# Attention with rotation, then a convolution-gated MLP: rotation spread over pairs of slots, other order of sums, splits of w_out on VectorE

### Which function is being tuned?

```python
def rotate(x):
    x1, x2 = (x[..., :half], x[..., half:])
    return np.concatenate([x1 * cos - x2 * sin, x1 * sin + x2 * cos], axis=-1)
scores = scale * np.matmul(rotate(q), rotate(k).transpose(0, 1, 3, 2))
scores = scores - np.max(scores, axis=-1, keepdims=True)
attn = np.exp(scores)
attn = attn / (np.sum(attn, axis=-1, keepdims=True) + 1e-09)
x = heads_side_by_side(np.matmul(attn, v))           # [4, 576, 512]
h = np.maximum(x @ w_in, 0.0)                        # w_in [512, 1024]
# conv_out: 3 taps along the sequence, one filter per column of h
gate = 1.0 / (1.0 + np.exp(-conv_out))
y = h * gate @ w_out                                 # w_out [1024, 512]
```

### Which lines change?

Tables say in which slots each rotation product, load and weight split stands; most of their entries change. The four splits of w_out move from GpSimd to VectorE, and so do seven of the sine products (one was there before). The values are cut at key block 3 instead of 5. MLP jobs are listed per pair of slots, and output jobs move a little. On VectorE and ScalarE the small operations of a pair stand in another order. y is stored one slot after its job instead of four.

```diff
-    VALUES = ((0, 5), (5, KB))
+    VALUES = ((0, 3), (3, KB))
-    STAGE = [(H_, 0), (O_, 0, 0), (H_, 1), (O_, 0, 1), (H_, 2), (O_, 1, 0), (H_, 3), (O_, 1, 1), (H_, 4), None,
-             (H_, 5), (O_, 2, 0), (H_, 6), (O_, 2, 1), (H_, 7), (O_, 3, 0), None, (O_, 3, 1)]
+    JOBS = [((H_, 0),), ((H_, 1), (O_, 0, 0), (O_, 0, 1)), ((H_, 2), (O_, 1, 0)), ((H_, 3), (O_, 1, 1)),
+            ((H_, 4),), ((H_, 5), (O_, 2, 0)), ((H_, 6), (O_, 2, 1)), ((H_, 7), (O_, 3, 0), (O_, 3, 1)), (),
+            ((H_, 0), (O_, 0, 0)), ((H_, 1), (O_, 0, 1)), ((H_, 2), (O_, 1, 0)), ((H_, 3),),
+            ((H_, 4), (O_, 1, 1)), ((H_, 5), (O_, 2, 0)), ((H_, 6), (O_, 2, 1)), ((H_, 7), (O_, 3, 0)),
+            ((O_, 3, 1),)]
...
-        WEIGHTS_AT = [14, 18, 22, 26, 36, 40, 44, 48]
-        FIRST_WEIGHTS_LOW = WEIGHTS_AT[:KD]
-        WEIGHTS_LOADED_AT = [11, 12, 13, 15, 16, 17, 18, 20]
-        FIRST_VALUES_LOADED_AT = [6, 10]
-        FIRST_LOADS_AT = [None, None, 0, 5]
-
-        COS_AT = [(29, 29), (31, 32), (39, 39), (45, 45)]
-        ADD_AT = [(30, 31), (34, 35), (42, 44), (48, 49)]
-        FIRST_COS_AT = [None, (0, 1), (5, 6), (9, 10)]
-        FIRST_ADD_AT = [None, (2, 3), (7, 8), (12, 13)]
-        FIRST_SIN_AT = [None, None, (3, 4), (8, 9)]
+        WEIGHTS_AT = [14, 21, 22, 24, 37, 42, 45, 49]
+        WEIGHTS_LOADED_AT = [6, 9, 10, 14, 16, 17, 19, 25]
+        FIRST_VALUES_LOADED_AT = [0, 14]
+        FIRST_LOADS_AT = [None, None, 0, 6]
+
+        COS_AT = [(27, 28), (34, 35), (37, 40), (44, 46)]
+        ADD_AT = [(30, 31), (36, 37), (42, 43), (49, 49)]
+        FIRST_COS_AT = [None, (1, 1), (4, 6), (9, 9)]
+        FIRST_ADD_AT = [None, (3, 3), (6, 8), (11, 12)]
+        FIRST_SIN_AT = [None, None, (3, 7), (8, 10)]
+        RAW_AT, SWAPPED_AT = [24, 32, 32, 37], [22, 31, 36, 44]
+        SIN_ON_VECTOR = [(0, 1), (0, 5), (1, 6), (1, 7), (2, 6), (2, 7), (3, 6), (3, 7)]
...
-                done = finished_output(s - 4)
+                done = finished_output(s - 0)
...
+            def times_sin(b, j):
+                dve.wait_ge(xs_in[j], 16 * (b + 1))
...
+                nc.vector.tensor_tensor(w, w, sin_t[:, :], ALU.mult).then_inc(sin_by_vector, 1)
...
+                for c in range(2 * KD):
+                    if WEIGHTS_AT[c] in (s - 2, s - 2 + 1):
+                        weights_low(c)
...
-            def weights_low(c):
-                _, raw, hi, lo = weight_chunk(c)
-                pool.wait_ge(w_hi_done, c + 1)
-                nc.gpsimd.tensor_tensor(lo, raw, hi.bitcast(F32), ALU.subtract).then_inc(w_split, 1)
```

More of the change, by code:

```diff
@@ L50, in rope_attention_conv_gated_mlp @@
     H_, O_ = "hidden", "output"
-    STAGE = [(H_, 0), (O_, 0, 0), (H_, 1), (O_, 0, 1), (H_, 2), (O_, 1, 0), (H_, 3), (O_, 1, 1), (H_, 4), None,
-             (H_, 5), (O_, 2, 0), (H_, 6), (O_, 2, 1), (H_, 7), (O_, 3, 0), None, (O_, 3, 1)]
-    assert len(STAGE) == STEPS and MLP0 % 2 == 0 and END % 2 == 0
+    JOBS = [((H_, 0),), ((H_, 1), (O_, 0, 0), (O_, 0, 1)), ((H_, 2), (O_, 1, 0)), ((H_, 3), (O_, 1, 1)),
[3 more added lines that the diff above has]
+            ((O_, 3, 1),)]
+    assert len(JOBS) == STEPS and MLP0 % 2 == 0 and END % 2 == 0
     ctx = ExitStack()
@@ L102, in rope_attention_conv_gated_mlp @@
         exchanged = [sem("exchanged_even"), sem("exchanged_odd")]
-        w_hi_done, w_in_split, w_split = sem("w_hi_done"), sem("w_in_split"), sem("w_split")
-        cos_done, sin_done, sin_first, rotated = sem("cos_done"), sem("sin_done"), sem("sin_first"), sem("rotated")
+        w_hi_done, w_in_split, w_out_split = sem("w_hi_done"), sem("w_in_split"), sem("w_out_split")
+        cos_done, sin_done, sin_by_vector, rotated = sem("cos_done"), sem("sin_done"), sem("sin_by_vector"), sem("rotated")
         scores, maxima, exps = sem("scores"), sem("maxima"), sem("exps")
@@ L156, in stretch_closed_at, with jobs @@
             return what[0] if what is not None and what[1] == len(VALUES) - 1 else None
-        def unit_at(s):
[L160 to L170, removed]
+        def jobs(s):
+            i, at = divmod((s - MLP0) // 2, STEPS)
+            if s % 2 == 1 or i < 0:
+                return []
+            g = 2 * i + (at >= STEPS // 2)
+            return [(g, job) if job[0] == H_ else (g - 1, job) for job in JOBS[at]
+                    if (g < STAGES if job[0] == H_ else 0 < g <= STAGES)]
+        def unit_at(s):
+            for g, job in jobs(s):
+                if job[0] == H_:
+                    return NF * g + job[1]
+            return None
         def finished_output(s):
-            what = output_at(s)
-            return None if what is None or what[2] == 0 else what[:2]
+            for g, job in jobs(s - 1):
+                if job[0] == O_ and job[2] == 1:
+                    return g, job[1]
+            return None
         def output_bank(g, d):
@@ L230, in sins_before @@
         def sins_before(g):
-            return g - (g > 1)
+            return sum(divmod(r, H) not in SIN_ON_VECTOR for r in range(g))
         def alone(engine):
@@ L301, in _ @@
                     for p in range(PAIRS):
-                        if r == SPLIT + TB * (p + 1):
+                        if r == RAW_AT[p]:
                             sp.wait_ge(scores, SLOTS * (b - 1) + SPLIT + TB * (p + 1))
@@ L305, in _ @@
                                 load_raw(b, j)
-                        at = SPLIT + TB if p == 0 else ADD_AT[p - 1][1] + 1
-                        if r == at:
+                        if r == SWAPPED_AT[p]:
                             for j in (2 * p, 2 * p + 1):
@@ L375, in output_step @@
                     if ND * g + d == 0:
-                        pe.wait_ge(w_split, KD)
+                        pe.wait_ge(w_out_split, KD)
                     elif g < STAGES - 1 or d < 2:
@@ L395, in _ @@
             for s in range(0, END, 2):
-                for r in (s, s + 1):
-                    if r < N_SLOTS:
-                        score(r)
+                if s < N_SLOTS:
+                    score(s)
+                if s + 1 < N_SLOTS:
+                    score(s + 1)
                 values = values_at(s)
@@ L401, in _ @@
                     times_v(*values)
[L402 to L408, removed]
+                m = unit_at(s)
+                if m is not None:
+                    hidden_unit(*divmod(m, NF))
+                for g, job in jobs(s):
+                    if job[0] == O_:
+                        output_step(g, job[1], job[2])
         @block.scalar
@@ L463, in u_high @@
                 if m == NF:
-                    act.wait_ge(w_split, KD)
+                    act.wait_ge(w_out_split, KD)
                 if m >= 2 * NF and m % NF == 0:
@@ L484, in _ @@
                     copy_y(*done)
[L485 to L494, removed]
+                k = stretch_ending(s - SHIFT)
+                if k is not None:
+                    exp_shift(k)
+                if s < N_SLOTS:
+                    exp_tile(s)
                 k = stretch_closed_at(s)
@@ L497, in _ @@
                     x_high(k)
+                if s + 1 < N_SLOTS:
+                    exp_tile(s + 1)
+                m = unit_at(s)
                 if m is not None:
                     relu(m)
-                    first_tap(m)
[L501 to L505, removed]
+                k = stretch_ending(s + 1 - SHIFT)
+                if k is not None:
+                    exp_shift(k)
+                m = unit_at(s - 2)
+                if m is not None:
+                    gate(m)
+                if s + 1 in WEIGHTS_AT:
+                    weights_high(WEIGHTS_AT.index(s + 1))
+                m = unit_at(s)
+                if m is not None:
+                    first_tap(m)
+                m = unit_at(s - 2)
+                if m is not None:
+                    u_high(m)
+                if s in WEIGHTS_AT:
+                    weights_high(WEIGHTS_AT.index(s))
         @block.vector
@@ L519, in times_cos @@
                     nc.vector.tensor_tensor(x, x, cos_t[:, :], ALU.mult).then_inc(cos_done, 1)
+            def times_sin(b, j):
+                dve.wait_ge(xs_in[j], 16 * (b + 1))
+                if (b, j) == SIN_ON_VECTOR[0]:
+                    dve.wait_ge(sin_in, 16)
+                w = xs_of(b, j)
+                nc.vector.tensor_tensor(w, w, sin_t[:, :], ALU.mult).then_inc(sin_by_vector, 1)
             def rope_add(b, j):
@@ L523, in rope_add @@
                 dve.wait_ge(cos_done, g + 1)
-                if g == 1:
-                    dve.wait_ge(sin_first, 1)
+                if (b, j) in SIN_ON_VECTOR:
+                    dve.wait_ge(sin_by_vector, SIN_ON_VECTOR.index((b, j)) + 1)
                 else:
@@ L580, in apply_gate, with weights_low @@
                                                op1=ALU.mult).then_inc(gated, 1)
-            def first_weights_low(c):
+            def weights_low(c):
                 _, raw, hi, lo = weight_chunk(c)
                 dve.wait_ge(w_hi_done, c + 1)
```

(60 more changed lines are left out.)

### What did one profiled run look like?

The page is one execution under the profiler, slowest core; times in us unless marked ns, Lnnn a source line. Parts: engine busy times, 40 slices in busy tenths (PEclk is TensorE's granted clock), DMA queues, the critical chain, the costliest instruction groups (busy, mean ns, idle before and its releaser), DMA issues.

```text
span 484.8 us, 15400 instructions
## 1 busy us (share of the span) xinstructions
PE 411.7 (85%) x6144; PEld 320.1 (66%) x6144; DVE 392.3 (81%) x649; ACT 289.4 (60%) x937; POOL 350.9 (72%) x527
## 2 busy tenths in 40 slices
PE   0656766968759998898899988997999999999987
PEld 0112333746528786786768776885778788999987
DVE  4789998899887799999787999899787978754630
ACT  1556763665657675666566765675566876544541
POOL 3377789998897688988796688987776877832210
PEclk9999986888879999999899999999999999999999
DMA  8065664510401163422312435412302223300001
GB/s 311 32 215 162 223 205 146 180 38 29 148 3 52 40 216 100 148 94 64 122 54 63 141 134 159 163 52 60 115 16 64 63 64 89 108 14 18 26 26 49
DMA packets 26232, 48.56 MB, mean 100 GB/s; under 512 B 8496, under 2 KB 12592, under 8 KB 26160
## 3 DMA queue, kind: packets, MB, share of 16 engines
q1 hardware_dynamic: 26160, 47.58, 30.2%
HBM read 42.55 MB, written 4.72 MB: 97 GB/s over the span
## 4 chain that ended last, share of the span: by engine, by line
PE 54%; DVE 21%; POOL 11%; issue 7%; ACT 3%; DMA 2%; SPq 1%; POOLq 0%; DVEq 0%; ACTq 0%
PE banks L346 11%; PE banks L327 9%; PE banks L367 7%; PE banks L389 6%; PE banks L390 5%; PE banks L391 5%; DVE stats L538 5%; PE banks L368 5%; POOL P L667 5%; PE banks L369 5%; DVE conv L570 4%; DVE turned L560 3%; POOL xs L640 3%; ACT P L418 2%; POOL wo_lo L679 2%
## 5 line engine op out<-in xcount | busy, mean ns | idle before, releaser
L667 POOL TENSOR_SCALAR P<-P,recip,shift 128x288 f32<-128x288 f32 x288 | 203.5, 717 | 14.7 <-DVE recip L553 14.7
L418 ACT ACTIVATE P<-banks,stats 128x288 f32<-128x288 f32 x288 | 140.4, 499 | 78.8 <-DVE stats L538 78.5
L327 PE MATMUL banks<-R 64*32 64x288 f32 x2304 | 103.6, 461 | 46.2 <-DVE R L533 24.9
L538 DVE TENSOR_REDUCE stats<-banks 128x2 f32<-128x576 f32 x144 | 102.4, 747 | 35.2 <-PE banks L327 34.8
L560 DVE STREAM_TRANSPOSE turned<-P 128x576 f32<-128x576 f32 x144 | 109.3, 765 | 7.4 <-POOL P L667 7.4
L346 PE MATMUL banks<-turned,V 64*64 64x128 f32 (+1 forms) x2304 | 94.1, 308 | 21.4 <-DVE x_lo L565 21.4
L346 PEld LDWEIGHTS banks<-turned,V 64*64 64x64 f32 x2304 | 75.8, 144 | 52.1 <-issue 42.1
L570 DVE SCALAR_TENSOR_TENSOR conv<-h,taps,conv 128x288 f32<-128x288 f32 x128 | 87.4, 683 | 16.8 <-ACT conv L452 16.4
L327 PEld LDWEIGHTS banks<-R 64*32 64x32 f32 x2304 | 34.1, 112 | 92.0 <-ACT P L418 50.4
L367 PE MATMUL banks<-x_hi,wi_hi 128*128 128x290 f32 x256 | 83.8, 327 | 1.0 <-ACT h L443 1.0
L368 PE MATMUL banks<-x_lo,wi_hi 128*128 128x290 f32 x256 | 77.2, 301 | 0.0
(11 more groups left out here) (48 smaller groups left out, 617.8 us busy)
## 6 DMA issues: line engine op xcount, KB each, us to landing
V<-v_rows_dram SPq DMA_DIRECT2D x32, 576.0 KB, 4.2
R<-qk_dram SPq DMA_DIRECT2D x32, 288.0 KB, 4.6
xs<-qk_swapped_dram SPq DMA_DIRECT2D x28, 288.0 KB, 4.2
y_dram<-y_sb SPq DMA_DIRECT2D x32, 144.0 KB, 2.0
wi_raw<-w_in_dram SPq DMA_DIRECT2D x4, 512.0 KB, 6.3
wo_raw<-w_out_dram SPq DMA_DIRECT2D x4, 512.0 KB, 6.8
xs_more<-qk_swapped_dram SPq DMA_DIRECT2D x4, 288.0 KB, 6.0
stats<-stats SPq DMA_DIRECT2D x64, 2.5 KB, 1.7
```

What stands on the lines that cost most here:

```text
L327: last = nc.tensor.matmul(banks[quad:quad + 32, 2 * (s % 2) + n, 0:HALF], R[rows, 2 * p, queries(k, t, j)], R[rows, 2 * p + 1, q * HALF:(q ...
L418: last = nc.scalar.activation(P[:, s % RING, n, :], banks[:, 2 * (s % 2) + n, 0:HALF], ACT.Exp, bias=stats[:, k % STATS, 0, t, 0, n:n + 1] ...
L538: nc.vector.tensor_reduce(out=stats[:, k % STATS, 0, t, 0, :], in_=banks[:, 2 * (s % 2):2 * (s % 2) + 2, 0:HALF], axis=AX.X, op=ALU.max, n ...
L667: last = nc.gpsimd.tensor_scalar(p, p, recip[:, k % STATS, t, n:n + 1], shift[:, k % STATS, 0, t, n:n + 1], ALU.mult, ALU.mult)
```

### How fast was the old version?

| quantity | value |
|---|---|
| median of 3 runs | 488.13 us (487.4 to 492.05) |
| profiled execution: time, span | 486.6 us, 484.8 us |
| TensorE matmuls busy | 411.7 us, 85% |
| VectorE busy | 392.3 us, 81% |
| GpSimd busy | 350.9 us, 72% |
| ScalarE busy | 289.4 us, 60% |
| chain that ended last | PE 54%, DVE 21%, POOL 11%, issue 7% |

### Did it help?

The kernel now needs 3.1% less time.

| | before | after |
|---|---|---|
| median of 4 runs | 487.89 us (487.40 to 492.05) | 473.28 us (472.82 to 474.44) |
| profiled execution, span | 484.8 us | 472.6 us |
| TensorE matmuls busy | 411.7 us | 410.2 us |
| VectorE busy, instructions | 392.3 us, 649 | 393.4 us, 660 |
| GpSimd busy, instructions | 350.9 us, 527 | 334.3 us, 516 |

The ratio is 0.9689, 95% interval 0.9653 to 0.9725: 14.6 us less by the medians, twice the 7 us that were forecast, though inside the forecast range of 472 to 490 us.

The account below looks back on a forecast made before the run. TensorE was taken to bound the steady part, VectorE the stretches where the next batch's rotation falls. Terms: 488.1 - 4 (GpSimd's relief) - 6 (spreading, x's low part) + 3 (VectorE's added work) = 481.1 us; predicted 481 us, range 472 to 490.

Parts of the forecast that it names:

- TensorE sets the pace, and VectorE where the rotation falls: TensorE idles 1.0 of 60 us from 347 to 407 us; VectorE is busy 54.8 us from 287 to 347 us.
- spreading the rotation and x's low part ahead of the gate product return 2 us in each of three stretches, 6 us in all: From 167 to 347 us, three stretches holding a rotation's work should each return about 2 us: 6 us.
- GpSimd's relief is worth 4 us between 95 and 140 us: Of 21 us taken off GpSimd, some 4 us lie on the path, where its splits stand between normalisations.
- VectorE's 9.7 added us cost 3 us: Splits (4.9 us) and sine products (4.8 us) added to VectorE; about 3 us lie where VectorE sets the pace.
- the cut of the values moves nothing: Cutting the values at 3 instead of 5 key blocks moves work only inside TensorE: 0 us.
- The other side: VectorE, already busy 55.6 of 60 us from 47 to 107 us, lengthens the path: about 496 us; slower by over 1%: 0.17.

### Why the direction was right and the size wrong

**The main cause.** The gain is made where the next batch is rotated, and most of it comes from the new slots of the rotation: its cos products, its adds, the sine products that go with them and the loads that feed them. With these slots alone put back, the kernel took 486.9 us (before, measured beside it, 489.5 us; after 473.3 us); with them alone put into the kernel before it took 479.2 instead of 488.1 us. TensorE and VectorE have nearly the same work per batch (98.1 and 94.6 us of 106.0), with scores for only two slots between them, so a pair of slots in which VectorE has two us too much is not made up for later: first TensorE waits (2.29 us for x's low part in one pair), then its granted clock stands at 0.54 to 0.61 for 4 us, then VectorE waits for scores (3.32 us). After the change VectorE idles 5.0 instead of 11.4 us in the third batch, TensorE 3.6 instead of 7.9 us.

**Step: TensorE sets the pace, and VectorE where the rotation falls.** Right, and read from the right stretches. From 347 to 407 us TensorE idles nothing after and idled 1.0 us before; slot 142 starts 12.9 us earlier after the change, and 12.2 of these are won from slot 52 to 124, the second and third batch.

**Step: spreading the rotation and x's low part ahead of the gate product return 2 us in each of three stretches, 6 us in all.** This is the term that was mis-sized, and the step that failed. From slot 52 to 124, which hold two rotations, the kernel after needs 199.8 us and the kernel before 212.0 us: 12.2 us. With the rotation's slots alone put back they took 208.4 us, so 8.6 of the 12.2 us hang on them; by the medians of the whole kernel it is 11.8 to 13.6 us. The forecast took only some of TensorE's idle time as recoverable, and nothing for what hangs on it. The first such thing is the clock. In one kernel the same pair of slots, after the same wait of 2.28 us, took 7.2 us where the granted clock fell (mean 0.76) and 5.7 us where it didn't. The kernel before has two such falls from slot 52 to 124, in slots 82 and 118, which an estimate puts at 3 us; with the rotation's slots alone moved there was none. The second is the load of the last swapped halves, which GpSimd waited for (6.8 us between 100 and 400 us) and TensorE behind it. With one add moved a slot earlier, which also sends this load off a slot sooner and takes the add out of a crowded pair, the kernel took 485.5 instead of 488.6 us; how much of that is the load is open.

The second half of the step was wrong: with the order within a pair put back the kernel took 473.0 us, no slower than the kernel after. Nor is it the mere spreading: with three cos products moved out of crowded pairs and the rest left, the kernel took 492.0 instead of 488.1 us. There the late load took back most of the relief (slots 116 to 122 took 20.8 instead of 21.3 us); why the kernel as a whole became slower is only in part known.

**Step: GpSimd's relief is worth 4 us between 95 and 140 us.** About right in its place: slots 38 to 50 took 42.9 us before, 38.5 us after, and 41.9 us with the splits and sine products back on GpSimd, so 3.4 us. That kernel took 477.2 us, 3.0 to 3.9 us above the kernel after, with intervals that overlap. The forecast missed that slots 22 to 38 would lose 4.0 us (39.2 before, 43.2 us after). The cause is open. With the order within a pair put back these slots took 41.4 us, with GpSimd's work put back 41.4 us, with the old job list and cut of the values 43.6 us, with the rotation's slots put back 44.0 us, and with only the rotation's slots of later batches changed 39.4 us. So the rotation's slots of later batches are not it by themselves, and at least 2.2 us may lie with what was never put back: the new slots for the weights and for the first batch's rotation and loads.

**Step: VectorE's 9.7 added us cost 3 us.** The premise was wrong. VectorE is busy 393.4 us with 660 instructions, against 392.3 us with 649 before; with the eleven operations back on GpSimd it was busy 395.7 us. What was added (10.7 us by the rows: the w_out splits 5.5 us, the sine products 5.2 us) came back in other operations that read two tensors, which were shorter than in that kernel: the cos products 27.2 instead of 30.0 us, the taps 83.3 instead of 85.6, the gate products 37.5 instead of 42.2, the sums 7.7 instead of 10.2. They had been held up by GpSimd's, as the last part shows. Relief and price together were forecast at 1 us of gain and measured at 3.0 to 3.9 us.

**Step: the cut of the values moves nothing.** Not settled: with the old cut and the old job list together the kernel took 476.4 us, 1.8 us above the kernel after by the ratios and 3.1 by the medians, with overlapping intervals.

**The other side.** That VectorE's added work would lengthen the path to 496 us while GpSimd's relief became idle time was half seen: GpSimd waits 37 us for reciprocals after, 15 us before, but VectorE had hardly more work than before.

### What carries over to other kernels?

Where two engines have nearly the same load and a shallow buffer between them, count per step of the schedule, not per stage: a step that is 2 us too full costs more than 2 us, since the waiting passes to and fro and TensorE may return with half its clock. Move products, sums and their loads together, and look after each move for what still waits: here the cos products alone gained 1.0 us, the adds and their loads alone 4.4 us and the whole 8.8 us. Before two schedules are compared pair by pair, look at the granted clock of the pair: 1.5 us of difference can be the clock and not the schedule. An operation taken off GpSimd may also free VectorE, and its price on VectorE is then less than its own duration.

### What was unexpected of the hardware?

**Two-tensor operations of VectorE wait for GpSimd's.** Kernel before, timelines of the two engines at slot 64, GpSimd first:

```profile
180.27 1.91 POOL L640 TENSOR_TENSOR xs<-xs,sin_t 128x576 f32<-128x576 f32 x1
```

```profile
179.90 1.01 DVE L516 SCALAR_TENSOR_TENSOR R<-R,cos_t 128x576 f32<-128x576 f32 x1
180.83 1.96 DVE L519 TENSOR_TENSOR R<-R,cos_t 128x576 f32<-128x576 f32 x1
```

The sine product ends at 182.18; the cos product beside it takes 1.96 us instead of the 0.75 us that it takes undisturbed and ends at 182.79, 0.61 us after GpSimd's. GpSimd's product takes 1.91 instead of the usual 1.43 us too: it began while L516 was running. The transpose, which reads one tensor, takes 0.72 to 0.78 us in all 144 slots. The Trainium skill, in "SBUF — State Buffer", section "SBUF: two separate sides", says that a VectorE operation with two SBUF inputs and a GpSimd operation that reads SBUF lock each other out for the whole instruction. The trace agrees with that for such pairs of products. It holds for GpSimd's normalisation too, which reads one tensor: beside the two cos products, the gate product and x's low part of the crowded pair four of its instructions take 3.68 us, where two take 1.15 us a few us later.

```profile
334.71 3.68 POOL L667 TENSOR_SCALAR P<-P,recip,shift 128x288 f32<-128x288 f32 x4 [2.06 <-DVE recip L553]
343.06 1.15 POOL L667 TENSOR_SCALAR P<-P,recip,shift 128x288 f32<-128x288 f32 x2
```

VectorE's first cos product, begun beside that normalisation, takes 1.01 instead of 0.75 us.

**The clock falls after some waits of 2 us and not after others.** TensorE's wait of 2.29 us in the kernel before was followed by 4 us at 0.54 and 0.61. In the kernel with one add moved, two waits of 2.28 us in the same place of the schedule, each with a wait of 1.8 us 12.6 us ahead of it, were followed by a fall in the second batch and by none in the third. In the kernel with three cos products moved, a wait of 2.56 us was followed by none; the windows around it stay at full clock:

```profile
350.00:354.00 4.00, 1.62 (x24) 0.92 (x22) 2.94 (x6) 1.77 (x5) 4.00 (x7) 1.00 0.11 43
354.00:358.00 4.00, 3.57 (x60) 2.21 (x60) 4.00 (x9) 2.48 (x9) 4.00 (x7) 1.00 0.01 1
```

Stretches at the low clock also differ from kernel to kernel. Summed over slots 52 to 142 in steps of 2 us, length times what the granted clock lacks to 1, they come to 3.4 us before, 1.8 after, 6.0 with the tables put back, 7.8 with adds and swapped loads moved and 0.4 with the tables alone. The kernels with 6.0 and 7.8 us had times spread over 6 us (482.7 to 488.8, 482.1 to 488.2), the one with 0.4 over 1.5 us (478.5 to 480.0); but the kernel with one add moved had 4.3 us and a spread of 6.8 us.

Within one kernel the time goes with the granted clock of the execution. With adds and swapped loads moved, four executions at a mean of 0.964 took 482.1 to 482.5 us, five at 0.954 to 0.958 took 484.1 to 487.2 us, and one at 0.947 took 488.2 us; with one add moved it went from 482.7 us at 0.968 to 487.9 to 489.5 us at 0.947 and 0.948. The falls are therefore a good part of such a kernel's spread. Whether all of the spread is theirs is open, since waits of TensorE also precede the falls.
